# First batch of a retention and token-mixer kernel: squares on ScalarE, quotients on VectorE, weight splits inside the attention, row copies on two queues

## The diff under test

In the first batch ScalarE forms the squares, two blocks ahead of the logarithms, and VectorE the quotients; POOL has neither. Roundings 0 to 3, once between the sines, move into the attention: all of 0 to 11, two per block; 12 to 14 go behind hidden blocks. POOL's splits follow them. Of block 0's four row copies two are issued by ScalarE, behind three blocks' decays, and SyncE's two stand ahead of the gains' factors, not behind.

```diff
--- before.py
+++ after.py
@@ -327,7 +327,7 @@
                 elif b:
                     sp.wait_ge(s_mix.sem, s_mix.at(b - 1, 2 * C - 2))
                 to = rows[c % 3]
-                for r in range(2):
+                for r in range(2 if b or c else 1):
                     wide, fine = row(r)
                     sp.dma_start(to[wide, :, :, :], QKz[c % 2][:, r, 0:2, :, :]).then_inc(s_rows_in[c % 3].sem, 16)
                     sp.dma_start(to[fine, :, :, :], QKz[c % 2][:, r, 2, :, :]).then_inc(s_rows_in[c % 3].sem, 16)
@@ -439,10 +439,10 @@
                 sp.dma_start(U3[:, :, i, :], U.rearrange("(c p) r -> p c r", p=P)).then_inc(s_w["U"].sem, 16)
             for n in range(PIECES, STAGED):
                 load_piece(n)
-            gains_to_rows(0)
             to_rows(0, 0)
             load_qk(0, 2)
             to_rows(0, 1)
+            gains_to_rows(0)
             for b in range(B):
                 batch(b, b == B - 1)
             for i in range(2 * KD):
@@ -473,12 +473,10 @@
             assert done[0] == CONSTANTS
 
             def squares(b, c):
-                if b == 0:
-                    pool.wait_ge(s_a_first[c].sem, 16)
-                else:
-                    pool.wait_ge(s_a_in[c % A_BUFS].sem, s_a_in[c % A_BUFS].at(b - 1, c // A_BUFS + 1))
-                    pool.wait_ge(s_Q.sem, s_Q.at(b - 1, C))
-                    pool.wait_ge(s_exp.sem, s_exp.at(b - 1, C))
+
+                pool.wait_ge(s_a_in[c % A_BUFS].sem, s_a_in[c % A_BUFS].at(b - 1, c // A_BUFS + 1))
+                pool.wait_ge(s_Q.sem, s_Q.at(b - 1, C))
+                pool.wait_ge(s_exp.sem, s_exp.at(b - 1, C))
                 for j, to in enumerate((logr[:, c, :], phasor[:, c, 1, :])):
                     part = a_part(b, c, j)
                     ins = g.tensor_tensor(to, part, part, ALU.mult)
@@ -524,7 +522,7 @@
             def batch(b, last):
                 b_next = b + 1
                 for c in range(C):
-                    if b == 0 and c >= 1:
+                    if b == 0:
                         split(2 * c)
                         split(2 * c + 1)
                 if not last:
@@ -548,11 +546,6 @@
                 for m in range(4, TOK):
                     tok_rest(b, m)
 
-            for c in range(3):
-                squares(0, c)
-            quotients(0)
-            split(0)
-            split(1)
             for b in range(B - 1):
                 batch(b, False)
             batch(B - 1, True)
@@ -574,6 +567,19 @@
                 a.activation(ln_m2, ln_m2, ACT.Ln).then_inc(s_ln.sem, 1)
                 act.wait_ge(s_ln.sem, s_ln.at(b, c + 1))
                 a.activation(mag, ln_m2, ACT.Exp, scale=0.5).then_inc(s_mag.sem, 1)
+
+            def first_squares(c):
+
+                act.wait_ge(s_a_first[c].sem, 16)
+                a.activation(logr[:, c, :], a_part(0, c, 0), ACT.Square)
+                a.activation(phasor[:, c, 1, :], a_part(0, c, 1), ACT.Square).then_inc(s_sq.sem, 1)
+
+            def first_rows():
+
+                act.wait_ge(s_Q.sem, s_Q.at(0, 1))
+                wide, fine = row(1)
+                act.dma_start(rows[0][wide, :, :, :], QKz[0][:, 1, 0:2, :, :]).then_inc(s_rows_in[0].sem, 16)
+                act.dma_start(rows[0][fine, :, :, :], QKz[0][:, 1, 2, :, :]).then_inc(s_rows_in[0].sem, 16)
 
             def log_reciprocals(b, c):
 
@@ -720,8 +726,8 @@
                 for c in range(C):
                     attention(b, c)
                     if b == 0:
-                        for n in range(4 + 2 * c, min(6 + 2 * c, STAGED)):
-                            round_piece(n)
+                        round_piece(2 * c)
+                        round_piece(2 * c + 1)
                 rows_of_x(b, C - 1)
                 for n in range(KD):
                     u_high(b, n)
@@ -744,6 +750,8 @@
                             half_angle(b_next, turn_at[n])
                         if n - 3 in turn_at:
                             sin_cos(b_next, turn_at[n - 3])
+                    if b == 0 and 0 <= n - F < STAGED - 2 * PIECES:
+                        round_piece(2 * PIECES + n - F)
                     if n in tok_at:
                         tok_high(b, tok_at.index(n))
                     if n == 2 * F - 2:
@@ -783,23 +791,26 @@
                 a.activation(part[0], raw, ACT.Copy).then_inc(s_rounded.sem, 1)
 
             act.wait_ge(s_const.sem, CONSTANTS)
-            log_magnitude(0, 0)
+            first_squares(0)
+            first_squares(1)
             for c in range(C):
-                if c + 1 < C:
-                    log_magnitude(0, c + 1)
-                log_reciprocals(0, c)
+                log_magnitude(0, c)
+                if c + 2 < C:
+                    first_squares(c + 2)
+                if c >= 1:
+                    log_reciprocals(0, c - 1)
+            log_reciprocals(0, C - 1)
             nc.scalar.preload_act_table_set("trig_and_small")
             for c in range(C):
                 half_angle(0, c)
             for c in range(C):
                 sin_cos(0, c)
-                if c < 4:
-                    round_piece(c)
             nc.scalar.preload_act_table_set("natural_log_exp_and_others")
             decays(0, 0)
             decays(0, 1)
+            decays(0, 2)
+            first_rows()
             gains(0)
-            decays(0, 2)
             for b in range(B - 1):
                 batch(b, False)
             batch(B - 1, True)
@@ -857,6 +868,11 @@
                     .then_inc(s_span.sem, 1)
                 dve.wait_ge(s_span.sem, s_span.at(b, 1))
                 d.tensor_tensor(gain[:, :, :], gain[:, :, :], marks[:, 0, :, 1:C], ALU.add).then_inc(s_span.sem, 1)
+
+            def first_quotient(c):
+
+                dve.wait_ge(s_rden.sem, s_rden.at(0, c + 1))
+                d.tensor_tensor(phasor[:, c, 1, :], a_part(0, c, 1), phasor[:, c, 1, :], ALU.mult).then_inc(s_quot.sem, 1)
 
             def half_tangent(b, c):
 
@@ -1104,6 +1120,7 @@
                     denominator(0, c - 1)
                 if c >= 2:
                     log_decay(0, c - 2)
+                    first_quotient(c - 2)
                     half_tangent(0, c - 2)
             for c in range(C):
                 sum_turns(0, c)
```

## The program it belongs to

```python
def _attn_ref(q, k, v, a_re, a_im):
    mag = np.sqrt(a_re * a_re + a_im * a_im)
    scale = np.minimum(mag, 0.999) / (mag + 1e-06)
    a_re_n, a_im_n = (a_re * scale, a_im * scale)
    for t in range(S):
        new_re = ar * S_re - ai * S_im
        new_im = ar * S_im + ai * S_re
        S_re, S_im = (new_re + kv[t], new_im)
        y[:, :, t] = einsum('bhd,bhde->bhe', q[:, :, t], S_re)

def _moe_ref(x, U, V, w_ch1, w_ch2):
    u = x + (x.transpose(0, 2, 1) @ U @ V).transpose(0, 2, 1)
    return u + np.maximum(u @ w_ch1, 0.0) @ w_ch2

def _moe2_ref(x, w_theta, w_tok_r, w_tok_i, w_ch):
    theta = x @ w_theta
    u = x + w_tok_r @ (x * cos(theta)) + w_tok_i @ (x * sin(theta))
    return u + np.maximum(u @ w_ch, 0.0)
```

## Where the time went without the edit

| what | value |
|---|---|
| time, median of 3 runs (lowest to highest) | 799.25 us (798.03 to 802.24) |
| the profiled execution: time, span | 800.68 us, 799.0 us |
| granted clock of TensorE, mean | 0.994 |
| busy in the span: PE, DVE, ACT, POOL | 708.4, 507.8, 409.5, 238.8 us |
| 0 to 70 us: PE, DVE, ACT, POOL busy | 1.51, 58.74, 44.87, 27.95 us |
| last of the row copy's issues begins, lasts; copy lands | 67.89, 0.62; 72.0 us |
| first matmul on copied rows | 72.04 us |
| one table load on ScalarE | 1.28 us |
| end of attention of batch 0: remainder of u starts | 117.84 us |

### One profiled run, no edit

The page is one execution under the profiler, slowest core; times in us unless marked ns, Lnnn a source line. Parts: engine busy times, 40 slices in busy tenths (PEclk is TensorE's granted clock), DMA queues, the critical chain, the costliest instruction groups (busy, mean ns, idle before and its releaser), DMA issues.

```text
span 799.0 us, 13063 instructions
## 1 busy us (share of the span) xinstructions
PE 708.4 (89%) x4944; PEld 683.0 (85%) x4944; DVE 507.8 (64%) x896; ACT 409.5 (51%) x899; POOL 238.8 (30%) x193
## 2 busy tenths in 40 slices
PE   0004989999999989999999989999999989999998
PEld 0004869999998979999999979999999869999997
DVE  7985847699548837687548837687538732223644
ACT  5854847665453727674553727674553631123441
POOL 7230654244440034223340034223350001113350
PEclk9999999999999999999999999999999999999999
DMA  9606570010136770010136770010136741000111
GB/s 323 189 0 151 157 238 22 0 40 1 41 100 198 199 237 21 1 41 1 40 100 189 209 236 22 1 41 1 41 99 182 215 129 51 1 1 1 40 61 59
DMA packets 42734, 73.45 MB, mean 92 GB/s; under 512 B 8784, under 2 KB 23376, under 8 KB 42672
## 3 DMA queue, kind: packets, MB, share of 16 engines
q1 hardware_dynamic: 42672, 72.63, 30.3%
HBM read 48.96 MB, written 4.72 MB: 67 GB/s over the span
## 4 chain that ended last, share of the span: by engine, by line
PE 80%; DVE 10%; ACT 3%; issue 3%; DMA 2%; SPq 2%; POOL 0%; POOLq 0%; DVEq 0%; ACTq 0%
PE bank L1125 77%; DMA region<-stream 1%; PE bank L1286 1%; DVE logr L835 1%; PE bank L1206 1%; PE bank L1135 1%; DVE phasor L885 1%; PE bank L1165 1%; DVE stream L891 1%; DVE phasor L872 1%; DVE logr L814 1%; DVE phasor L881 1%; DVE qk L902 1%; DMA region<-qk 1%; SPq L332 1%
## 5 line engine op out<-in xcount | busy, mean ns | idle before, releaser
L1125 PE MATMUL bank<-uT,w_sb 128*128 128x384 f32 x864 | 168.9, 344 | 3.4 <-DVE uT L1023 3.4
L1125 PE MATMUL bank<-hT,w_sb 128*128 128x384 f32 x864 | 164.8, 336 | 0.0
L1125 PE MATMUL bank<-tok,z 128*128 128x384 f32 x864 | 158.6, 337 | 1.0 <-POOL tok L507 0.5
L1125 PEld LDWEIGHTS bank<-uT,w_sb 128*128 128x128 f32 x864 | 155.2, 193 | 4.6 <-DVE uT L1023 3.4
L1125 PEld LDWEIGHTS bank<-hT,w_sb 128*128 128x128 f32 x864 | 151.1, 188 | 0.1
L1125 PEld LDWEIGHTS bank<-tok,z 128*128 128x128 f32 x864 | 149.2, 188 | 2.1 <-POOL tok L507 2.1
L1029 DVE SCALAR_TENSOR_TENSOR hT<-bank,hT 128x384 fp32r<-128x384 f32 x96 | 52.8, 550 | 80.5 <-ACT hT L666 80.4
L666 ACT ACTIVATE hT<-bank 128x384 fp32r<-128x384 f32 x96 | 46.5, 485 | 91.9 <-PE bank L1125 91.6
L1135 PE MATMUL bank<-ident,stream 128*128 128x128 f32 x72 | 10.5, 285 | 65.1 <-DVE stream L902 65.1
L507 POOL TENSOR_TENSOR tok<-tok_low,tok 128x768 fp32r<-128x768 f32 x20 | 38.3, 1917 | 87.6 <-ACT tok L696 87.6
L1135 PEld LDWEIGHTS bank<-ident,stream 128*128 128x128 f32 x72 | 8.7, 147 | 65.2 <-issue 65.1
(11 more groups left out here) (142 smaller groups left out, 1316.5 us busy)
## 6 DMA issues: line engine op xcount, KB each, us to landing
stream<-in_qk SPq DMA_DIRECT2D x24, 384.0 KB, 3.9
tok_low<-in_w_tok SPq DMA_DIRECT2D x20, 384.0 KB, 3.3
stream<-in_a SPq DMA_DIRECT2D x19, 384.0 KB, 4.6
scale<-in_w_tok SPq DMA_DIRECT2D x16, 384.0 KB, 4.2
w_raw<-in_w SPq DMA_DIRECT2D x12, 384.0 KB, 7.2
region<-stream SPq DMA_DIRECT2D x16, 256.0 KB, 3.5
region<-qk SPq DMA_DIRECT2D x16, 256.0 KB, 3.5
stream<-in_v SPq DMA_DIRECT2D x16, 192.0 KB, 3.9
```

The costliest lines, as they stand in the source:

```text
L1125: return t.matmul(o, lhsT, rhs, start=start, stop=stop, is_transpose=turned)
```

## On the chip

The kernel now needs 0.69% less time.

The changed kernel takes 794.37 us (793.90 to 795.17, 5 runs) against 799.25 us before: ratio 0.9931, 95% interval 0.9910 to 0.9952. That is 4.9 us less by the medians, where 10.3 us had been forecast. The profiled execution has a span of 793.4 us (799.0 before), and the mean granted clock of TensorE is 0.989 (0.994 before).

The account below looks back on a forecast made before the run. VectorE was taken to bound the kernel until the first matmuls on attention data at 72.0 us. The terms 4.7 + 6.1 + 1.9 - 2.4 gave 10.3 us won, so 789.0 us, range 785.5 to 792.5.

Parts of the forecast that it names:

- magnitudes: Start of the kernel: squares and quotients off POOL let the phase stage begin near 32 us, not 36.7; 4.7 us won.
- phases: Phase stage: without POOL splits six blocks take 15 us, not 21.1, as splits go to the attention; 6.1 us won.
- row copies: First block's copies: two on each of two queues, ahead of the gains' factors, instead of seven issues on one; 1.9 us won.
- given back: Before the hidden layer: splits 10 and 11 delay squares, magnitude sum and remainder, so hidden matmuls start late; 2.4 us lost.
- that stretch: Start of the kernel: POOL's work slows VectorE; the magnitude sum took 1.27 us against 0.56 with POOL idle.
- Roundings behind the hidden blocks: Hidden layer: roundings moved behind the attention fall on a stage that PE bounds; nothing lost.
- The pace of a block: Start of the kernel: ScalarE's work takes some 3.9 us per block, just under VectorE's pace.
- The way to slower that I had named: ScalarE's squares: ten table loads, 12.8 us, giving 801.8 us; slower by over 0.5% had chance 0.02.

## Afterwards

### Why the prediction was wrong: the gain came, and three holes behind it took half

**The direction and the front part held.** I had forecast 789.0 us, from 4.7 us (magnitudes) plus 6.1 (phases) plus 1.9 (row copies) less 2.4 given back. Measured was 794.37 us against 799.25. Up to the first matmul on copied rows the profiles show 3.6, 6.1 and 1.8 us won, 11.5 of the 12.7 forecast. With the row copies alone changed the kernel took 797.53 us (ratio 0.9979), with squares and quotients alone 796.20 us (0.9961).

**The main cause of the outcome: what moving the splits wins, it gives back entirely.** With the roundings and splits alone moved the kernel took 800.32 us, ratio 1.0003 (0.9990 to 1.0015), though its phase stage ended 6.2 us earlier. The change is faster by what its other two parts give. I had booked 6.1 less 2.4, so 3.7 us, for this part. Three steps failed.

*The hand-back before the hidden layer was under-sized.* I had seen the order rightly: splits 10 and 11, then the next batch's squares on POOL, then its magnitude sum on VectorE, then the remainder of u. I sized it at 2.4 us and it was 3.1: in the changed kernel the distance from the low-rank product to the remainder went from 2.19 to 5.25 us. The sum and its companion took 1.17 and 0.98 us, not the 0.56 and 0.35 of an idle POOL, because POOL's next squares ran beside them; I had counted 0.8 us for both, and they took 2.1. I had named that stretch for the start of the kernel and not applied it here. With the sum put behind the remainder in the first batch, the distance was 2.19 us again, with all splits in their new place, and the kernel took 790.34 us. With the squares put in front of the splits instead, the sum did not wait but met a split and took 1.71 us: 791.71 us.

*The clock was left out.* In the forecast a pause of TensorE was counted at its length. With the hidden layer 3.1 us late TensorE paused for 4.0 us, its granted clock was at 0.50 (1.2 GHz) from 108 to beyond 114 us, and the first 27 hidden matmuls took 7.17 us instead of 4.92: another 2.2 us. This is shown from both sides. With 17 idle matmuls in that pause, and the remainder just as late, they took 4.92 us. With 3 us of idle fills in VectorE's list of the kernel before, they took 6.99 us and the kernel 804.48 us. How much of the 2.2 us is the long pause's depends on what stands against it. The kernel before's profile has the full clock behind its short pauses of 1.23 and 0.91 us; five of seven profiles with the same two pauses have the half clock behind them and 6.45 to 6.49 us for the 27 matmuls, and against those the long pause adds 0.7 us. With the magnitude sum alone moved, so that the pause was short again, the matmuls still took 6.47 us. What decides between the two is not shown. The Trainium skill, "TensorE: Matmul & The Clock Gate", Part 1, says that activity releases a throttle. The trace agrees: with the pause filled the slow matmuls are gone. The same part of the Trainium skill says that the number of slow matmuls varies from run to run of one kernel. The trace is in line with it: at equal pauses the 27 matmuls take 4.92 us in one profile and about 6.5 in another.

*Roundings behind the hidden blocks were booked at nothing.* I argued that TensorE bounds that stage. It does, with little to spare: the last three roundings, between ScalarE's work for the next batch, pushed a split and three remainders on POOL under VectorE's phase work, whose operations went from 0.34, 0.56 and 0.95 us to 1.29, 1.26 and 1.77, and the hidden remainders behind them were late. The second half of the hidden layer took 37.4 us instead of 36.2. With these three roundings in a gap of ScalarE ahead of the first state copy the distance from the first remainder to the first angle matmul fell by 1.1 us (73.7 to 72.6), and the kernel took 789.02 us against 790.34 without that step, a difference that the intervals of the two do not settle. In the run with all fifteen roundings placed inside the attention, none of them behind the hidden blocks, the distance was 72.5 us and TensorE's wait for the hidden remainders was gone too.

**The start was over-forecast by 1.1 us.** I had the phase stage begin near 32 us; it began at 33.1. The pace of a block was right (3.9 us; measured 3.95 on ScalarE). What I carried it through to left out the small operations of the last block on VectorE: marks, middle and two gains, which lie between 31.25 and 32.04 us of its chain. That could be 0.8 of the 1.1 us; it is read from rows and not tested by a run, and the kernel before has the same four in the same place (35.45 to 36.24 us). Which way the quotients lie matters little: with them back on POOL the stage began 0.7 us later, by the stretch that I had used. The way to slower that I had named, table loads around the squares, did not come about: ScalarE loads a table at 0.81 and at 29.14 us and none between, and its squares follow each other at about 0.41 us.

**The contention behind the hand-back and the late roundings** is the same one: VectorE operations with their data in SBUF took longer while POOL worked, here by 0.6 us (the sum beside squares of 0.8 to 1.1 us) up to 1.6 us each (the phase operations of the kernel before beside splits of 1.8 to 2.2 us). Moving five splits to the first attention block shows that a split is not free anywhere VectorE is waited for: scaling and turning queries and keys went from 0.96 and 1.83 us to 2.08 and 4.92, and the kernel took 793.86 us although the remainder of u followed the low-rank product in 2.19 us again. The Trainium skill, "SBUF — State Buffer", section "SBUF: two separate sides", calls the pair of ports that VectorE and GpSimd share an exclusive lock in which the later one waits. The numbers fit that; no run here shows the port itself.

**The sum.** In the profiles 11.5 us won up to the attention and 0.3 in it, less 3.1, 2.2 and 1.2, plus 0.4 in the rest, make 5.6 us, the difference of the spans. Of the 10.3 us forecast the start and the copies lack 1.2 us, the hand-back 0.7, the clock 2.2 and the late roundings 1.2; 0.7 us came from stages that the forecast left alone. The ratio's interval allows 3.8 to 7.2 us.

### What to carry to other kernels

Work moved off a critical stage has to be followed to its new place on both engines: what stands behind it in the same in-order list, and what it slows by running beside it. A pause of TensorE costs its length and then, where the clock falls, nearly half the time of the slow stretch behind it; count both, and look at the granted clock at every such pause of the kernel before, too. Where a pause can't be shortened, a few idle matmuls of the right length can be worth nearly as much as the change at hand: here nine per batch gave 3.9 us between the medians of 789.02 and 785.09 (3.5 us by the ratios), and the whole change 4.9.

### What the runs showed of the hardware

- Two pauses of TensorE of 1.23 and 0.82 to 0.92 us with 0.8 us of matmuls between them stand before 46 hidden layers in the thirteen profiles without idle matmuls in all batches. Behind 37 of them the 27 matmuls start at half clock (6.36 to 6.53 us, once 7.67), behind 9 at full clock (4.92 to 4.96 us). Which of two equal short pauses brings the half clock is open. Behind the pauses of 3.8 to 4.0 us it came in all three profiles that had one (6.99 to 7.26 us).
- So a stretch at half clock cost 1.4 to 1.6 us on 27 matmuls after the short pauses (2.7 once), and 2.1 to 2.3 us after a pause of 4 us.
- Idle matmuls of 128x128 in f32 take 0.22 to 0.23 us each, many in a row, and hold the clock at 1.00 for as long as they fill the pause; if they outlast it they cost their overhang (795.91 us with 34, 792.71 with 17).
